# The running sum of a gated attention computed in two parts, the second behind the second job's split

**Profile.** One profiled execution on the slowest core, in us unless ns is written; L12 is line 12 of the kernel. 1 busy time (PEld: TensorE's weight loads), 2 busy tenths in 40 slices (PEclk: granted clock), 3 DMA queues, 4 the chain that ended last, 5 costly groups with the idle time before them and its releaser, 6 DMA issues.

```text
span 953.3 us, 16860 instructions
## 1 busy us (share of the span) xinstructions
PE 912.0 (96%) x5992; PEld 895.2 (94%) x5992; DVE 641.0 (67%) x1369; ACT 482.3 (51%) x1071; POOL 339.1 (36%) x453
## 2 busy tenths in 40 slices
PE   3779899999999999999999999999999999999998
PEld 2578899999999999999999999999999999999998
DVE  6889878877766667664226587868577675676750
ACT  4777776676565655644223445443344443444420
POOL 6867555544243342331001423342133422234200
PEclk9999999999999999999999999999999999999999
DMA  3645232222222122200030342222131112111101
GB/s 117 217 154 159 76 110 66 66 67 93 66 63 59 41 88 66 63 9 15 15 122 2 117 138 95 88 68 73 39 134 60 51 50 76 53 58 54 45 1 67
DMA packets 32225, 71.42 MB, mean 75 GB/s; under 512 B 3600, under 2 KB 18032, under 8 KB 32112
## 3 DMA queue, kind: packets, MB, share of 16 engines
q1 hardware_dynamic: 32144, 70.36, 23.3%
HBM read 60.40 MB, written 9.88 MB: 74 GB/s over the span
## 4 chain that ended last, share of the span: by engine, by line
PE 93%; issue 2%; DVE 2%; ACT 1%; POOL 1%; DMA 1%; SPq 0%; POOLq 0%; DVEq 0%; ACTq 0%
PE bank L1417 28%; PE bank L1292 24%; PE bank L1424 16%; PE bank L1312 8%; PE bank L1243 6%; PE bank L1273 6%; PE bank L1259 5%; DVE soft L942 0%; POOL soft L548 0%; DMA qk_st<-cum_row 0%; DMA qk_raw<-in_qk 0%; ACT soft L619 0%; ACT qk_st L610 0%; DMA x_raw<-in_s 0%; POOL qk_st L539 0%
## 5 line engine op out<-in xcount | busy, mean ns | idle before, releaser
L548 POOL TENSOR_SCALAR soft<-soft,rden 128x576 f32<-128x576 f32 (+4 forms) x160 | 102.3, 658 | 215.5 <-DVE rden L928 215.5
L1292 PE MATMUL bank<-xs_hi,w_hi 128*128 128x256 f32 (+1 forms) x576 | 173.7, 302 | 2.5 <-DVE xs_lo L963 1.9
L1292 PE MATMUL bank<-xs_hi,w_lo 128*128 128x256 f32 (+1 forms) x576 | 170.4, 296 | 0.0
L1292 PE MATMUL bank<-xs_lo,w_hi 128*128 128x256 f32 (+1 forms) x576 | 170.3, 296 | 0.0
L942 DVE CUSTOM_DVE_ANT_0 soft<-bank,causal 64x576 f32<-64x576 f32 (+4 forms) x160 | 85.3, 540 | 46.1 <-PE bank L1243 44.7
L619 ACT ACTIVATE soft<-soft,neg_max 64x576 f32<-64x576 f32 (+4 forms) x160 | 96.0, 600 | 36.0 <-DVE neg_max L942 34.8
L1292 PEld LDWEIGHTS bank<-xs_hi,w_hi 128*128 128x128 f32 x576 | 109.1, 189 | 4.0 <-DVE xs_lo L963 2.1
L1292 PEld LDWEIGHTS bank<-xs_lo,w_hi 128*128 128x128 f32 x576 | 109.3, 190 | 1.1
L1292 PEld LDWEIGHTS bank<-xs_hi,w_lo 128*128 128x128 f32 x576 | 109.1, 189 | 0.0
L1243 PE MATMUL bank<-qk_st 128*128 128x256 f32 (+4 forms) x384 | 92.8, 358 | 16.9 <-DMA qk_st<-cum_row 14.0
L951 DVE TENSOR_TENSOR pt_lo<-bank,pt_hi 128x320 fp32r<-128x320 f32 (+4 forms) x160 | 76.0, 488 | 47.3 <-ACT pt_hi L626 45.3
(11 more groups left out here) (127 smaller groups left out, 2188.8 us busy)
## 6 DMA issues: line engine op xcount, KB each, us to landing
qk_raw<-in_qk SPq DMA_DIRECT2D x32, 576.0 KB, 3.9
raw_even<-in_w SPq DMA_DIRECT2D x18, 512.0 KB, 3.6
raw_odd<-in_w SPq DMA_DIRECT2D x17, 512.0 KB, 3.4
w_raw<-in_w SPq DMA_DIRECT2D x16, 384.0 KB, 3.9
v_raw<-in_v SPq DMA_DIRECT2D x32, 160.0 KB, 2.2
y_raw<-y_dram SPq DMA_DIRECT2D x3, 1536.0 KB, 8.3
outT<-o_stage SPq DMA_DIRECT2D x24, 192.0 KB, 1.9
qk_raw<-in_qk SPq DMA_DIRECT2D x8, 256.0 KB, 3.2
```

The source lines that it names most:

```text
L548: nc.gpsimd.tensor_scalar(part, part, rden[n % 2][:, i:i + 1], 1.0, ALU.mult, ALU.mult).then_inc(prob_done, 1)
L1292: ins = nc.tensor.matmul(up_ps[g][:, 0:width1(c)], up1_w(w, f, g, kc), x[:, kc, 0:width1(c)], start=(kc == 0 and at == 0), stop=(kc == KC ...
```

**Starting point.**

| | before |
|---|---|
| median of three runs | 954.92 us |
| profiled execution, own time | 955.04 us |
| its span | 953.3 us |
| PE busy | 912.0 us (96%) |
| DVE busy | 641.0 us (67%) |
| ACT busy | 482.3 us (51%) |
| POOL busy | 339.1 us (36%) |
| granted TensorE clock | 1.0 |

**Task.**

```python
# q, k, v: (4, 8, 576, 64); s: (4, 8, 576)
scores = scale * np.matmul(q, k.transpose(0, 1, 3, 2))
s_pos = np.maximum(s, 0.0)
cum = np.cumsum(s_pos, axis=-1)
bias = -(cum[:, :, :, None] - cum[:, :, None, :])
scores = np.where(causal, -1000000000.0, scores + np.minimum(bias, 0.0))
attn = softmax(scores)
x = (attn @ v) as (2304, 512)
x = np.maximum(np.maximum(x @ w1, x @ w2), x @ w3) @ w_out      # d_ff 768
return ((x @ w_a) * (x @ w_b)) @ w_out2                        # d_ff 1536
```

**Patch.** The maximum, the scan, the scaling and the subtraction are each cut into an instruction for columns 0 to 255 and one for columns 256 to 575; the second scan starts from the first's last column. The clearing of `qk_st` is cut at the same column, and for both buffers. The first parts stand where the whole chain stood, and the second parts behind the splits of job 1. The store of `cum_row` to `cum_dram` moves from ahead of the slots to the start of slot 2, behind the second part of the chain, and job 8's bias load also waits for the four clearings.

```diff
@@ SyncE
             load_qk(2)
             load_w1(0)
-            sp.dma_start(cum_dram, cum_row[:, :, :].bitcast(F32)).then_inc(cum_stored, 16)
...
             for n in range(N_SLOTS):
+                if n == 2:
+                    sp.wait_ge(cum_split, 2)
+                    sp.dma_start(cum_dram, cum_row[:, :, :].bitcast(F32)).then_inc(cum_stored, 16)
                 if n != FIRST[0] - 1 and live(n + prepared(n) + 1):
                     load_qk(n + prepared(n) + 1)
...
                     if n + 2 == HEADS:
+                        sp.wait_ge(st_init, 4)
                         sp.wait_ge(cum_stored, 16)
@@ VectorE
-            nc.vector.memset(qk_st[0][0:DH, 2:4, :].bitcast(F32), 0.0).then_inc(st_init, 1)
+            for b in range(2):
+                nc.vector.memset(qk_st[b][0:DH, 2:4, 0:SPLIT].bitcast(F32), 0.0).then_inc(st_init, 1)
             dve.wait_ge(s_loaded, 16)
-            nc.vector.tensor_scalar(s_pos, cum_s, 0.0, None, ALU.max).then_inc(cum_step, 1)
-            dve.wait_ge(cum_step, 1)
-            dve.wait_ge(ones_ready, 1)
-            nc.vector.tensor_tensor_scan(cum_s, ones, s_pos, 0.0, ALU.mult, ALU.add).then_inc(cum_ready, 1)
-            dve.wait_ge(cum_ready, 1)
-            nc.vector.tensor_scalar(cum_row[:, 2, :], cum_s, 1 / SCALE, None, ALU.mult).then_inc(cum_ready, 1)
-            dve.wait_ge(cum_ready, 2)
-            nc.vector.scalar_tensor_tensor(out=cum_row[:, 3, :], in0=cum_s, scalar=1 / SCALE,
-                                           in1=cum_row[:, 2, :].bitcast(F32), op0=ALU.mult, op1=ALU.subtract
-                                           ).then_inc(cum_split, 1)
+
+            def cum_part(part):
+
+                lo, hi = ((0, SPLIT), (SPLIT, SEQ))[part]
+                nc.vector.tensor_scalar(s_pos[:, lo:hi], cum_s[:, lo:hi], 0.0, None, ALU.max).then_inc(cum_step, 1)
+                dve.wait_ge(cum_step, part + 1)
+                if part == 0:
+                    dve.wait_ge(ones_ready, 1)
+                nc.vector.tensor_tensor_scan(cum_s[:, lo:hi], ones[:, lo:hi], s_pos[:, lo:hi],
+                                             0.0 if part == 0 else cum_s[:, lo - 1:lo], ALU.mult, ALU.add
+                                             ).then_inc(cum_ready, 1)
+                dve.wait_ge(cum_ready, 2 * part + 1)
+                nc.vector.tensor_scalar(cum_row[:, 2, lo:hi], cum_s[:, lo:hi], 1 / SCALE, None, ALU.mult
+                                        ).then_inc(cum_ready, 1)
+                dve.wait_ge(cum_ready, 2 * part + 2)
+                nc.vector.scalar_tensor_tensor(out=cum_row[:, 3, lo:hi], in0=cum_s[:, lo:hi], scalar=1 / SCALE,
+                                               in1=cum_row[:, 2, lo:hi].bitcast(F32), op0=ALU.mult, op1=ALU.subtract
+                                               ).then_inc(cum_split, 1)
+
+            cum_part(0)
...
             split_q(0)
             split_k(0)
-            nc.vector.memset(qk_st[1][0:DH, 2:4, :].bitcast(F32), 0.0).then_inc(st_init, 1)
             split_q(1)
             split_k(1)
+            cum_part(1)
+            for b in range(2):
+                nc.vector.memset(qk_st[b][0:DH, 2:4, SPLIT:].bitcast(F32), 0.0).then_inc(st_init, 1)
```

**Forecast.** TensorE, 96% busy, sets the end, but its packed stage begins only at the tenth slot, so savings at the start count. 954.9 - 2.5 for the earlier start + 0.5 for the moved store = 952.9 us, range 951.5 to 954.6.

**After the run.** The edit hardly moved the run time (-0.34%).

| | before | after |
|---|---|---|
| median | 954.92 us (954.62 to 955.87, 7 runs) | 951.92 us (951.67 to 952.25, 7 runs) |
| ratio of after to before | | 0.9966, 95% interval 0.9955 to 0.9977 |
| span of the profiled execution | 953.3 us | 950.1 us |
| PE busy | 912.0 us | 912.9 us |
| DVE busy | 641.0 us | 646.6 us |

The change is faster by 3.0 us, 0.34% with an interval of 0.23% to 0.45% (2.2 to 4.3 us). TensorE's work and its granted clock (1.0 in both) stay; the time went out of the start. The tenths of TensorE before the change are 9 in the fourth slice and 8 in the fifth, not 8 and 9.

A forecast was written before the change was run, and what follows sets the result against it.

The forecast's parts named there:

- The chain is serial and saved microseconds reach the end nearly whole: At the start, before TensorE's packed stage at the tenth slot: scan and splits take 3.63 us serially; savings mostly stay.
- The chain ends near 4.5 us and job 2's load goes at 7.4: Running sum by columns, 256 of 576: about 1.8 us, ending near 4.5 instead of 6.40; SyncE's load 3.1 us earlier.
- Job 0's reduction comes later, job 1's 1.5 us earlier: On VectorE, the rest of the chain and clearings delay job 0's to 10.9 from 10.04; job 1's near 14.0, from 15.48.
- a middle way: VectorE's side gains 1.5 us, the load-fed sides 3 us; they meet in later slots, and 2.5 us was counted.
- The moved store may take half a microsecond: Running sum's store, in slot 2 ahead of job 5's load and lasting 4.4 us, was counted as 0.5 us lost.
- The way to a slower kernel: The moved store holds job 4's bias and job 5's load for 4.4 us, ending at 956.9; slower was given 0.05.

**Why the prediction was right in its direction and short by a microsecond.**

The forecast was 952.9 us, a gain of 2.0; measured were 951.92 and 3.0, inside its range of 951.5 to 954.6.

**Main cause: the q and k loads of jobs 2 and 3 leave SyncE's in-order queue earlier.** A job is the attention of one head or of a part of one, and a slot is the loop step that runs it. Before, job 2's load stood behind job 1's bias load, and that behind the running sum and the clearing of the second buffer, which ended at 9.22 us. It was issued at 10.54; after, at 7.92, with job 3's at 9.28 instead of 12.36. With only the order of SyncE's issues changed, so that both loads went early, and VectorE's list left as it was, the kernel took 952.46 us against 955.32, a gain of 2.86 us. Holding job 2's load until 9.86 in the changed kernel, with the sum and the scores of job 0 left early, left a gain of 0.50 us (interval -0.1 to 1.5): 1.9 us of the lead were gone in job 2, and half a microsecond more went in job 7.

**"The chain is serial and saved microseconds reach the end nearly whole": right.** The lead of VectorE's reciprocal, 2.66 us in job 2, was still 2.83 us in job 15, at 119 us, 3.13 in job 39, at 441 us, and the span became 3.2 us shorter.

**"The chain ends near 4.5 us and job 2's load goes at 7.4": both a half microsecond early.** They were 5.06 and 7.92. Scaling by columns missed most at the first instruction, the maximum: it took 0.82 us for 256 columns where its share of the 1.08 us for 576 is 0.48. GpSimd's fill of `cum_row` ran from 2.40 to 3.45, and the maximum's end went with that fill and not with its own start: over 576 columns it ended at 3.75 when it began at 2.67 (1.08 us), and at 3.76 when both whole clearings went first and it began at 3.25 (0.51 us). The second maximum, over 320 columns, took 0.67 us beside GpSimd's clearing of `soft` and 0.32 us in a kernel where it came after it. The Trainium skill, "GPSIMD Engine Reference", section Specifications, says that GpSimd's interfaces to the on-chip memory are shared with VectorE, with contention for VectorE instructions that read two such operands or run in a two-port mode. The trace agrees with contention, by 0.67 us against 0.32; the maximum reads one operand, and no run here shows in which mode it ran.

The error on the chain did not reach the result, and that is luck. Job 2's load was forecast to go 3.1 us earlier and went 2.62, but the prediction then took off some 0.6 us for VectorE's delay, which cost nothing, and came to 2.5.

**"Job 0's reduction comes later, job 1's 1.5 us earlier": right in size, and free.** The reduction of job 0 began 1.1 us later (11.14 against 10.04) and that of job 1 at 13.93 against 15.48. The prediction took a middle way between VectorE's 1.5 us and the loads' 3 us. It need not have: by job 2 VectorE had the loads' whole lead, 2.66 us. In the kernel that only reordered the issues VectorE's reciprocals of jobs 0 and 1 came 0.8 and 0.7 us earlier than in the changed kernel, that of job 2 only 0.10 us earlier, and the gain was no larger (2.86 us). Giving the late clearings to GpSimd, so that job 0's reduction began at 9.82, brought no gain either; the kernel took 953.30 us against 955.29 before, 2.0 us less, but it lost half a microsecond elsewhere, in job 8, so it shows less.

**"The moved store may take half a microsecond": this term was wrong.** With the store put back ahead of the slots the kernel took 952.42 us against 955.29, a gain of 2.9 us and not more, and its lead in job 12 was 2.83 us against 2.85 with the store in slot 2. This accounts for 0.5 of the missing 1.0 us. The way to a slower kernel, by a store that holds the transfers behind it for its 4.4 us, did not come about either: the store took 3.7 us, and job 5's load behind it still went 2.41 us earlier than before (17.77 instead of 20.18).

**What was left out: job 3's load.** The sum followed job 2's load alone. Moved alone, that brought 1.25 us (953.76 against 955.01) and a lead of 1.40 us in job 2, since job 3's load, issued at 11.50 just behind 384 KB of weights and 432 KB of store, was taken up only at 16.15. With job 3's load moved ahead of these as well the lead was 2.76 us and the gain 2.86. In the change both come out of the queue earlier, and so the gain is whole. The forecast did not fail by it, but its reason was incomplete.

The other half of the missing microsecond is small pieces: the lead in job 2 was 2.66 us instead of 2.5, grew to 2.91 by job 36, and rose by 0.2 us between jobs 36 and 37. That last step is in the traces of all five kernels with the sum in two parts and in none of the three with the sum whole; its cause is open.

**What to carry to other kernels.**

When one engine issues all transfers in order, price a change at the start by the issue times of the next few loads of the pipeline, the second as well as the first: a load moved alone can be followed by one that is still late. Look also for the cheaper cure: here a reordering of the issues gave the gain of a rewrite of the running sum. A delay on an engine at the start need not cost anything: here 0.8 us on VectorE were made up two jobs later. And the time of an instruction that ran beside a busy neighbour is not one to scale by its columns.

**What the runs showed of the hardware.**

- A maximum on VectorE over 32x576 took 1.08 us from 2.67 us, 1.12 from 2.63 and 0.51 from 3.25, and ended at 3.75 or 3.76 each time; GpSimd's fill of 32x1152 ran beside it until 3.45. Over 32x320 it took 0.67 us from 7.42, beside GpSimd's clearing of 128x640 (until 7.92), and 0.32 us from 8.40, after it. This looks as if VectorE's instruction were held until GpSimd's ends; no run moved GpSimd's.
- GpSimd is slowed as well: its subtraction of 128x128 took 0.68 us beside VectorE's splits of 64x256, and 0.46 us when it ended before them.
- VectorE's split of 128x512 of the weights took 0.77 to 0.86 us when it began 0.2 to 0.3 us ahead of GpSimd's split of 128x256, and 1.10 us in the three traces where it began 0.5 us behind it.
- A q and k load of 256 KB was taken up 3.10 us after its issue with little else in flight (8.03 to 11.13), and 4.65 us after it behind 384 KB of weights and 432 KB of store (11.50 to 16.15, with GpSimd waiting for it). The Trainium skill, "Trainium Kernel Development and Optimization", section Key Constraints, says that transfers issued from the queues of SyncE, ScalarE and GpSimd all run on the same 16 engines and interleave. Here all come from SyncE's queue, and the 1.55 us of delay agree with sharing.
- The scan over 32 rows took 0.68 us for 256 columns, 0.87 for 320 and 1.35 for 576, so near 2.1 ns per column with 0.1 to 0.2 us beside it (worked out from the first and the last).
